# Turning the first expert tiles on TensorE, and fetching the third expert between the gathers

**Trace summary.** One profiled execution on the slowest core, in us unless ns is written; L12 is line 12 of the kernel. 1 busy time (PEld: TensorE's weight loads), 2 busy tenths in 40 slices (PEclk: granted clock), 3 DMA queues, 4 the chain that ended last, 5 costly groups with the idle time before them and its releaser, 6 DMA issues.

```text
span 770.4 us, 13216 instructions
## 1 busy us (share of the span) xinstructions
PE 736.8 (96%) x4275; PEld 598.3 (78%) x4276; DVE 365.0 (47%) x690; ACT 272.8 (35%) x444; POOL 384.4 (50%) x317
## 2 busy tenths in 40 slices
PE   8898999977999999999999899999999999999998
PEld 7676767755788878888888788888887888888886
DVE  3776472224546636547556654255443334342223
ACT  4777662223234234324243233243222222221221
POOL 7497916337888888888888894910110000000000
PEclk9999899998999999999999999999999999999999
DMA  9998637999876796666777844370201001010001
GB/s 183 227 240 242 227 126 199 257 250 275 214 204 197 161 240 208 200 181 197 207 201 234 222 141 124 100 269 0 55 29 55 27 18 38 0 54 0 0 1 54
DMA packets 137526, 112.82 MB, mean 146 GB/s; under 512 B 106248, under 2 KB 109488, under 8 KB 137456
## 3 DMA queue, kind: packets, MB, share of 16 engines
q1 hardware_dynamic: 119312, 60.55, 31.3%
q0 software_dynamic: 12464, 43.79, 19.5%
q10 hardware_dynamic: 5712, 7.99, 3.0%
HBM read 75.24 MB, written 23.59 MB: 128 GB/s over the span
## 4 chain that ended last, share of the span: by engine, by line
PE 80%; DMA 7%; POOL 4%; ACT 3%; issue 2%; DVE 2%; SPq 1%; ACTq 1%; POOLq 0%; DVEq 0%
PE p L1569 35%; PE p L1685 6%; PE p L1687 6%; PE p L1686 6%; PE p L1700 5%; PE p L1702 5%; PE p L1701 5%; DMA hT_halves<-h_halves 2%; DMA stage<-in_moe_w 2%; PE p L1522 1%; PE p L1376 1%; PE p L1554 1%; POOL w_lo L606 1%; DMA x_by_tile<-x_ring 1%; PE p L1396 1%
## 5 line engine op out<-in xcount | busy, mean ns | idle before, releaser
L606 POOL TENSOR_TENSOR w_lo<-stage,w_hi 128x1024 fp32r<-128x1024 f32 x56 | 141.9, 2534 | 4.7
L1569 PE MATMUL p<-w_hi,xT_hi 128*128 x240 | 97.2, 405 | 17.3 <-DVE xT_lo L1167 11.9
L1569 PE MATMUL p<-w_hi,xT_lo 128*128 x240 | 95.9, 399 | 0.0
L1569 PE MATMUL p<-w_lo,xT_hi 128*128 x240 | 95.7, 399 | 0.0
L1569 PE MATMUL p<-w_hi,hT_hi 128*128 x232 | 93.5, 403 | 0.0
L698 POOL DMA_INDIRECT y_pick<-y_by_tile,slots x20 | 19.4, 969 | 142.9 <-PE p L1672 129.6
L1569 PE MATMUL p<-w_hi,hT_lo 128*128 x232 | 90.6, 390 | 0.0
L1569 PE MATMUL p<-w_lo,hT_hi 128*128 x232 | 90.6, 390 | 0.0
L1261 DVE SCALAR_TENSOR_TENSOR f_h<-p,f_h 128x512 f32<-128x512 f32 x48 | 33.2, 691 | 119.8 <-ACT f_h L923 119.8
L861 ACT COPY h_row<-hT_halves 128x1024 uint16<-128x1024 uint16 x29 | 39.6, 1366 | 113.3 <-DMA hT_halves<-h_halves 62.4
L1197 DVE SCALAR_TENSOR_TENSOR hT_lo<-h_row,hT_hi 128x512 fp32r<-128x512 f32 x56 | 77.9, 1426 | 3.8 <-ACT hT_hi L868 3.8
(11 more groups left out here) (250 smaller groups left out, 1339.0 us busy)
## 6 DMA issues: line engine op xcount, KB each, us to landing
stage<-in_moe_w POOLq DMA_DIRECT2D x48, 512.0 KB, 4.4
w_land<-in_moe_w SPq DMA_DIRECT2D x16, 512.0 KB, 6.5
y_by_tile<-y_row ACTq DMA_DIRECT2D x29, 256.0 KB, 3.6
x_by_tile<-x_ring SPq DMA_DIRECT2D x28, 256.0 KB, 5.7
x_row<-x_by_tile SPq DMA_DIRECT2D x28, 256.0 KB, 4.3
x_tokens<-x_out SPq DMA_DIRECT2D x12, 256.0 KB, 4.2
v_win<-in_v SPq DMA_DIRECT2D x6, 384.0 KB, 5.9
out<-f_y SPq DMA_DIRECT2D x9, 256.0 KB, 2.0
```

What stands on the lines that cost most here:

```text
L606: pool.tensor_tensor(w_lo[:, par, cols], stage[:, c % STAGES, :], w_hi[:, par, cols].bitcast(F32), ALU.subtract).then_inc(lo_split, 1)
L1569: last = nc.tensor.matmul(bank, a, w, start=(c == 0 and i == 0), stop=(c == left_hi.shape[1] - 1 and i == 2))
```

**Starting point.**

- median of 3 runs: 769.34 us (767.99 to 774.19)
- time of the profiled execution: 772.15 us
- its span: 770.4 us
- TensorE busy: 736.8 us (96%)
- VectorE busy: 365.0 us (47%)
- ScalarE busy: 272.8 us (35%)
- GpSimd busy: 384.4 us (50%)
- mean granted TensorE clock: 0.986

**Reference program.**

```python
logits = x @ w_gate                                   # x: 1536 tokens x 512
noisy_logits = logits + np.log1p(np.exp(x @ w_noise)) * noise
top2 = np.argpartition(-noisy_logits, 2, axis=1)[:, :2]
...
for e in range(E):                                    # 8 experts, F = 1024
    for k in range(2):
        mask = top2[:, k] == e
        ...
        h = np.maximum(x[mask] @ w1[e], 0.0)
        out[mask] += top2_w[mask, k, None] * (h @ w2[e])
```

**Patch.** TensorE turns h of tiles 0 to 4 (BY_PE = 5), and the DMA those from tile 5 on. SyncE stores all tiles up to 23 before it loads row 5. On GpSimd the first three pieces of the third expert (e = 2) are fetched after tile 16's gather and no longer after tile 23's; and in each piece the fetch stands between the high and the low part, not before the high part.

```diff
@@ -63,7 +63,7 @@
 RING = 7
 ROWS = 2
 NEAR = TILES - 4
-STORED = (6, 12, 19, 24)
+BY_PE = 5
 GM = TPB * 2 * E
 GT_COLS = TPB * 32
 LOGITS_AT = 18
@@ -439,24 +439,20 @@
             def turn_halves(t):
 
                 for part in range(2):
-                    sp.wait_ge(halved[part], t)
-                    if t >= 2:
-                        sp.wait_ge(joined[part], t - 1)
+                    sp.wait_ge(halved[part], t - BY_PE + 1)
+                    if t > BY_PE:
+                        sp.wait_ge(joined[part], t - BY_PE)
                     sp.dma_start_transpose(hT_halves[:, part].rearrange("p a (c m) -> p (a c) m", m=P), h_halves[:, part].rearrange("p a f -> p (a f)")).then_inc(halves_turned[part], 16)
 
-            for t in range(FIRST, STORED[0]):
+            for t in range(FIRST, FIRST + RING):
                 store_tile(t)
             for t in range(FIRST, FIRST + ROWS):
                 load_row(t)
-            for t in range(1, len(STORED)):
-                turn_halves(t)
-                for stored in range(STORED[t - 1], STORED[t]):
-                    store_tile(stored)
-                if t >= ROWS:
-                    sp.wait_ge(x_turned, t + ROWS)
-                    load_row(t + FIRST)
-            for t in range(FIRST + len(STORED), TILES):
-                turn_halves(t - FIRST)
+            for t in range(FIRST + RING, 2 * NT):
+                store_tile(t)
+            for t in range(FIRST + ROWS, TILES):
+                if t - FIRST >= BY_PE:
+                    turn_halves(t - FIRST)
                 if t >= 2 * NT:
                     store_tile(t)
                 sp.wait_ge(x_turned, t - ROWS + 1)
@@ -593,15 +589,15 @@
                     if c == KD:
                         pool.wait_ge(tiles_done, tiles)
                         settled()
+                    cols = slice(c * CW, (c + 1) * CW)
+                    pool.wait_ge(staged[c % STAGES], 16 * (2 * (e - 2) + c // STAGES + 1))
+                    settled()
+                    pool.tensor_scalar(w_hi[:, par, cols], stage[:, c % STAGES, :], 1.0, 1.0, ALU.mult, ALU.mult).then_inc(hi_split, 1)
                     if c + STAGES - 1 < CHUNKS or following:
                         if c:
                             pool.wait_ge(lo_split, splits_of(e) + c)
                             settled()
                         fetch(source if c + STAGES - 1 < CHUNKS else following, (c + STAGES - 1) % CHUNKS)
-                    cols = slice(c * CW, (c + 1) * CW)
-                    pool.wait_ge(staged[c % STAGES], 16 * (2 * (e - 2) + c // STAGES + 1))
-                    settled()
-                    pool.tensor_scalar(w_hi[:, par, cols], stage[:, c % STAGES, :], 1.0, 1.0, ALU.mult, ALU.mult).then_inc(hi_split, 1)
                     pool.wait_ge(hi_split, splits_of(e) + c + 1)
                     pool.tensor_tensor(w_lo[:, par, cols], stage[:, c % STAGES, :], w_hi[:, par, cols].bitcast(F32), ALU.subtract).then_inc(lo_split, 1)
                     if c in (KD - 1, CHUNKS - 1):
@@ -655,16 +651,17 @@
             gather_tiles(FIRST, FIRST + 2)
             split_second(7, 1)
             pool.wait_ge(h_done, 2)
-            gather_tiles(FIRST + 2, 2 * NT)
+            def source_of(e):
+
+                return (lambda c: weight_piece(e, c)) if e < E else (lambda c: half_piece(0, c))
+
+            gather_tiles(FIRST + 2, FIRST + 2 * RING)
+            for c in range(STAGES - 1):
+                fetch(source_of(2), c)
+            gather_tiles(FIRST + 2 * RING, 2 * NT)
             pool.wait_ge(second_lo, len(SECOND))
             pool.sem_inc(w2_ready, 1)
             pool.wait_ge(tables_done, TABLE)
-            def source_of(e):
-
-                return (lambda c: weight_piece(e, c)) if e < E else (lambda c: half_piece(0, c))
-
-            for c in range(STAGES - 1):
-                fetch(source_of(2), c)
             load_weights(source_of(2), 2, source_of(3))
             gather_tiles(2 * NT, 2 * NT + 3)
             load_weights(source_of(3), 3, source_of(4))
@@ -849,22 +846,21 @@
             def halve(t):
 
                 act.wait_ge(h_half_done, t)
-                if is_later(t, 2):
-                    act.wait_ge(halves_turned[0], 16 * (t - 1))
+                if is_later(t, BY_PE + 1):
+                    act.wait_ge(halves_turned[0], 16 * (t - BY_PE))
                 nc.scalar.copy(h_halves[:, 0], bank_words[:, 0]).then_inc(halved[0], 1)
 
             def join(t):
 
-                act.wait_ge(halves_turned[1], 16 * t)
-                if is_later(t, 2):
-                    act.wait_ge(hT_lo_ready, t * 2)
+                act.wait_ge(halves_turned[1], 16 * (t - BY_PE + 1))
+                act.wait_ge(hT_lo_ready, t * 2)
                 nc.scalar.copy(row_words[:, 1], hT_halves[:, 1]).then_inc(joined[1], 1)
-                act.wait_ge(joined[1], t)
+                act.wait_ge(joined[1], t - BY_PE + 1)
 
             def hT_of_row(t, part, to=hT_hi):
 
                 if part == 0:
-                    act.wait_ge(joined[0], t)
+                    act.wait_ge(joined[0], t - BY_PE + 1)
                 nc.scalar.activation(half_of(to, part), h_row[:, part * BANK:(part + 1) * BANK], ACT.Relu).then_inc(hT_hi_ready, 1)
 
             def store_row(t):
@@ -896,19 +892,23 @@
                 store_row(t - 1)
 
             xT_out(0)
-            h_out(0, h_row[:])
-            xT_out(1)
-            hT_of_bank(0)
-            halve(1)
-            xT_out(2)
-            join(1)
-            act.wait_ge(spare_filled, 16)
-            with act.Fori(2, NEAR) as t:
+            for t in range(BY_PE):
+                h_out(t, h_row[:])
+                xT_out(t + 1)
+                hT_of_bank(t)
+                if t == 1:
+                    act.wait_ge(spare_filled, 16)
+                if t >= 1:
+                    store_row(t - 1)
+            halve(BY_PE)
+            xT_out(BY_PE + 1)
+            join(BY_PE)
+            with act.Fori(BY_PE + 1, NEAR) as t:
                 tile(t)
             for t in range(NEAR, TILES - 1):
                 near_tile(t)
             h_out(TILES - 1, last_h_row)
-            hT_of_bank(1, last_hT_hi)
+            hT_of_bank(BY_PE, last_hT_hi)
 
 
             def xT_part(i, m, par):
@@ -1180,15 +1180,14 @@
             def halve(t):
 
                 dve.wait_ge(h_done, t + 2)
-                if is_later(t, 2):
-                    dve.wait_ge(halves_turned[1], 16 * (t - 1))
+                if is_later(t, BY_PE + 1):
+                    dve.wait_ge(halves_turned[1], 16 * (t - BY_PE))
                 nc.vector.tensor_copy(h_halves[:, 1], bank_words[:, 1]).then_inc(halved[1], 1)
 
             def join(t):
 
-                dve.wait_ge(halves_turned[0], 16 * t)
-                if is_later(t, 2):
-                    dve.wait_ge(hT_lo_ready, t * 2 - 1)
+                dve.wait_ge(halves_turned[0], 16 * (t - BY_PE + 1))
+                dve.wait_ge(hT_lo_ready, t * 2 - 1)
                 nc.vector.tensor_copy(row_words[:, 0], hT_halves[:, 0]).then_inc(joined[0], 1)
 
             def hT_of_row(t, part, to=hT_lo, hi=hT_hi):
@@ -1201,10 +1200,10 @@
                 dve.wait_ge(xT_hi_ready, t + 1)
                 lo_part(xT_lo, xT_bank, xT_hi).then_inc(xT_lo_ready, 1)
 
-            def tile(t, first=False):
+            def tile(t):
                 halve(t)
                 xT_out(t + 1)
-                y_out(t - 2, first)
+                y_out(t - 2)
                 hT_of_row(t - 1, 0)
                 hT_of_row(t - 1, 1)
                 join(t)
@@ -1223,13 +1222,15 @@
                     y_out(t - 1, bank=last_y_bank)
 
             xT_out(0)
-            xT_out(1)
-            hT_of_bank(0)
-            halve(1)
-            xT_out(2)
-            join(1)
-            tile(2, True)
-            with dve.Fori(3, NEAR) as t:
+            for t in range(BY_PE):
+                xT_out(t + 1)
+                if t >= 1:
+                    y_out(t - 1, t == 1)
+                hT_of_bank(t)
+            halve(BY_PE)
+            xT_out(BY_PE + 1)
+            join(BY_PE)
+            with dve.Fori(BY_PE + 1, NEAR) as t:
                 tile(t)
             for t in range(NEAR, TILES - 1):
                 near_tile(t)
@@ -1613,8 +1614,8 @@
                 pe.wait_ge(w1_ready, loads)
                 pe.wait_ge(xT_lo_ready, t + 1)
                 for part in range(2):
-                    if is_later(t, 2):
-                        pe.wait_ge(halved[part], t - 1)
+                    if is_later(t, BY_PE + 1):
+                        pe.wait_ge(halved[part], t - BY_PE)
                     last = part_products(h_bank[:, BANK * part:BANK * (part + 1)], range(KD), xT_hi, xT_lo, lambda c: w(c * F + BANK * part))
                     last.then_inc(h_done if part else h_half_done, 1)
 
@@ -1635,18 +1636,30 @@
             first_tile_product(first_weights[1]).then_inc(h_done, 1)
             turn_x(1)
             turn_h(0, h_row[:])
```

(38 more changed lines are left out.)

**Outcome.** Run time went up by 0.8%.

The changed kernel takes 773.83 us (median of 20 runs, 767.08 to 783.34), the kernel before in the same comparison 768.38 us (20 runs, 760.74 to 776.60). The ratio is 1.008, 95% interval 1.0054 to 1.0107: slower by 0.8%. It is taken without executions in a second, slower state of the chip, as two of the 20 after were (780.70 and 783.34 us). The profiled execution took 776.85 us, its span is 775.1 us.

What follows compares the result with a forecast made beforehand. TensorE, 96% busy over the whole span, was taken to bound the kernel around the change. Removing 9.8 + 3.5 + 5 us and adding 3.5 + 4 us was to gain about 11 us: 758 us, range 750 to 766.

Steps and rivals of the forecast that it cites:

- The removed stops: TensorE, 140 to 250 us: waits of 9.8 us for xT_lo and 3.5 for GpSimd's weights, plus some 5 us slow clock, go.
- The four added turns: TensorE turns h for four more tiles, eight transposes each, replacing DMA transposes of tiles 1 to 4; cost 3.5 us.
- The new stop for row 5: SyncE stores all gathered tiles before loading row 5, which TensorE wants near 167 us; a new 4 us stop was assumed.
- The slow clock: After a stop, about eight matmuls run at 0.43 us pitch instead of 0.23: about 1.6 us each time, some 5 in all.
- GpSimd further ahead: Third expert's first pieces fetched among the gathers, each piece losing a wait: GpSimd gains over 12 us, w1 ready near 182.
- the 3.5 us stop: TensorE's wait for GpSimd's weights between 140 and 250 us, 3.5 us, expected to be removed.
- Each piece loses a wait of 0.6 us in front of its fetch: In GpSimd's weight pieces, a 0.6 us wait before each fetch goes, part of GpSimd's gain of over 12 us.
- Later work follows TensorE, since GpSimd is as far ahead: After the edited stretch, later work was to follow TensorE's gain of about 11 us, GpSimd being as far ahead.
- The other side as named: Strongest rival: gathers slowed by 1.5 MB of weights hold row 5 past 190 us, the clock falls again, time 775 us.

**Why the prediction was right at the start of the stage and wrong in the end.**

The prediction said 758 us, 11 us faster than before. Measured were 773.83 us, 0.8% slower (ratio 1.008, interval 1.0054 to 1.0107).

**The main cause.** In the change GpSimd fetches a weight piece between its high and its low part, and no longer waits for a low part before the next high part. With that its instructions on SBUF follow one another without a gap. Two VectorE operations that work within SBUF, hT_lo (the low part of the turned h) and the copy into h_row, then get in only at a fetch, one to a piece. hT_lo takes 2277 ns in the mean in place of 1426. In the late expert stage VectorE's chain of a tile so lasts longer than TensorE's 11.5 us, 14.3 us where it was followed, and TensorE waits for xT_lo: 15.4 us in ten stops, with a slower clock behind the longer ones. The proof is in both directions: with the fetch put back in front of the high part alone, the rest of the change kept, the kernel took 759.03 us (ratio to before 0.9874, interval 0.9802 to 0.9946); with the fetch moved alone, in the kernel before, it took 788.92 us (1.0266, interval 1.0173 to 1.0359). With the fetch left between the parts, but the low part awaited before the next high part, it took 751.93 us (0.9767, interval 0.9693 to 0.9842). So this one part costs about 2.1% in the changed kernel (1.008 / 0.9874, from two comparisons) and 2.7% in the one before, and the rest of the change gains 1.3%.

**The removed stops: right.** Said: 9.8 us of waits for xT_lo, 3.5 us for the third expert's weights and some 5 us of slow clock go. Between 130 and 200 us TensorE's busy time rose from 56.72 to 68.48 us at a granted clock of 1.00 in place of 0.90, and at tile 8 the changed kernel was 15.2 us ahead. The four added turns were counted at 3.5 us, and that is what they measured: a tile with its turn took 12.3 us (x turned at 141.86 and 154.12 us), one without 11.4. The new stop for row 5 was counted at 4 us and measured 0.97. The slow clock was counted at 5 us and was worth about 7 (an estimate: 0.10 of the 70 us). By the prediction's own sum the lead should have been about 11 us; with these two sizes put right it is 15.8.

**GpSimd further ahead: right, and worth no more than the 3.5 us stop.** Said: it gains over 12 us and the third expert's w1 is ready near 182 us. It started at 157.10 us and not at 175.49, the last low part of that w1 ended at 173.6 us and not at 194.1, and the stop of 3.5 us is gone. But after that GpSimd stood 59.6 us waiting for TensorE to free the buffers, so its shorter piece bought no more time.

**"Each piece loses a wait of 0.6 us in front of its fetch": the step that failed.** The wait was counted as an idle time of GpSimd that ends, and so as a gain; what ends with it on VectorE was put at nothing. It was also, with the fetch beside it, a 1.4 us opening in which VectorE got at SBUF: in the run with the fetch put back in front, an hT_lo ended and a copy into h_row was done within one such opening (253.81 to 255.22 us). The rows to see this by were there: on the page of the kernel before hT_lo averages 1426 ns, while the shortest in its trace takes 676 ns, so half its busy time was already waiting. The page "SBUF — State Buffer" of the Trainium skill, section "SBUF: two separate sides", says that VectorE (in a two-port mode, or with two SBUF inputs while GpSimd reads SBUF) and GpSimd take a shared pair of ports as an exclusive lock for a whole instruction. This case agrees: beside GpSimd instructions that read SBUF, hT_lo with two SBUF inputs took 2277 ns in the mean, and in the run that took one of them from PSUM 678 to 683 ns for each of 42.

**"Later work follows TensorE, since GpSimd is as far ahead": fell with it.** It looked at GpSimd only and not at VectorE. At tile 8 the lead was 15.2 us. Then 21.0 us were lost up to tile 30, most of it in stops for xT_lo of 0.7 to 2.9 us and the slower clock behind them. With the fetch put back in front the lead was kept, 15.8 us at tile 30. xT_lo itself was never slow, 0.68 us after (median) and 0.69 before; it stands in VectorE's and ScalarE's fixed order behind the copy into h_row, which stands behind hT_lo.

**The other side as named: right in the time, wrong in the reason.** It was said that the kernel could end at 775 us, because 1.5 MB of weights slow the gathers and row 5 comes after 190 us. The time came, the reason did not: the gathers ended earlier (the last issued at 155.44 us and not at 160.39), and TensorE waited 0.97 us for row 5 and turned it at 167.52 us. Who had only the time would have taken this for a confirmation.

**What to carry to other kernels.**

Before you close a gap on GpSimd, look at what VectorE does in it: if the mean of a VectorE operation with two SBUF inputs, or of a copy within SBUF, is well above its shortest (here 1426 against 676 ns), it may already be waiting for GpSimd, and the gap is its turn. A gap of 0.2 to 0.6 us between long GpSimd instructions can be worth more than the same time saved on GpSimd (here 2.1 to 2.7% of the kernel), above all when GpSimd is ahead of the engine that sets the time. And read a lead at the places where it is won and where it is spent: the median alone hid a gain of 15 us and a loss of 21.

**What the runs showed of the hardware that had not been expected.**

- VectorE's busy time contains its wait for GpSimd: 412.5 us with the gapless GpSimd, 352.2 us with the same 682 instructions and the fetch in front. It is not a measure of its work.
- The wait can be longer than any one GpSimd instruction: hT_lo went up to 4598 ns (by the line of hT_lo in the changed kernel), while the longest GpSimd part beside it took 2.4 us. A high part right behind a low part goes first; a fetch of 0.6 to 0.8 us lets one VectorE operation in. A gap of 0.20 us behind the low part is enough to let one in as well.
- It goes the other way too: with the low part awaited first, GpSimd's high part took 1168 ns in the mean against 1065, and once 1.63 us; with the fetch in front it is the low part, 2532 ns in the mean against 2424.
